# Pooled attention and a mish feed-forward: earlier placing of the first loads, the first hi/lo splits and the first mish

### What does this kernel compute?

```python
def _attn_ref(q, k, v):                       # q, k, v: 4 x 8 x 1152 x 64
    q_pool = q.reshape(B, H, S // 2, 2, D).mean(axis=3)
    scores = 1.0 / np.sqrt(D) * np.matmul(q_pool, k.transpose(0, 1, 3, 2))
    scores = scores - np.max(scores, axis=-1, keepdims=True)
    attn = np.exp(scores)
    attn = attn / (np.sum(attn, axis=-1, keepdims=True) + 1e-09)
    return np.matmul(attn, v)

def _moe_ref(x, w_in, w_out):                 # x: 2304 x 512, w_in: 512 x 2048
    h = x @ w_in
    sp = np.where(h > 20.0, h, np.log1p(np.exp(np.minimum(h, 20.0))))
    return (h * np.tanh(sp)) @ w_out

x = attn_out.transpose(0, 2, 1, 3).reshape(B * S // 2, H * D)
out = _moe_ref(x, w_in, w_out)
```

### What was edited?

Loads: ScalarE issues the first pair's queries and the second half of its keys, and SyncE the first half. For the following pairs SyncE issues the queries ahead of the keys. The first block of the next pair's keys is turned in step 1 of a pair and no longer in step 0 (K_AT). Splits: the first three w_in blocks are split in twelve parts of 128x256, one in every second step from 108 to 130 (ScalarE) and 109 to 131 (VectorE), and the first 512 tokens in eight parts of 128x256, in steps 136 to 143 (ScalarE) and 137 to 144 (VectorE); nothing of the kind is left in step 144 itself but the last token part on VectorE. The three w_in_hi blocks lie behind attention's buffers, and other buffers change places with them. Mish: the mish of group 0 and its split into g_hi and g_lo come in step 146, before the feed-forward's loop.

```diff
--- before.py
+++ after.py
@@ -54,7 +54,7 @@
     LAG = 4
     VISITS = [[(0, 2), (2, 4), (4, 6), (6, 8), (8, 9)], [(0, 3), (3, 5), (5, 7), (7, 9)]]
-    K_AT = [0, 2, 4]
+    K_AT = [1, 2, 4]
     Q_AT = [3, 5, 7]
@@ -156,6 +156,7 @@
         factor = place("factor", [PART, 2, 2])
         sums = place("sums", [PART, 4])
         recip = place("recip", [PART, 4])
+        attention_end = at[0]
         W_B = 4 * KT_N * GF * PART
@@ -172,8 +173,9 @@
         w_in_hi = [None] * NG
         x_hi = over("x_hi", [PART, KT_N, CH], F32R, X_B)
         x_lo = over("x_lo", [PART, KT_N, CH], F32R, X_B)
-        for n in range(3):
-            w_in_hi[n] = over(f"w_in_hi{n}", [PART, KT_N, GF * PART], F32R, W_B)
+        w_out_raw, w_out_lo, w_out_hi = [None] * NG, [None] * NG, [None] * NG
+        for n in range(5, NG):
+            w_out_hi[n] = over(f"w_out_hi{n}", [PART, GF, DM], F32R, W_B)
         o_sb = [over("o_sb0", [PART, DM], F32, 4 * DM, early_end)]
         spot[0] = probs_at
         t_sb = over("t_sb", [PART, GF * CH], F32, G_B)
@@ -182,7 +184,6 @@
         for n in range(3, NG):
             w_in_hi[n] = over(f"w_in_hi{n}", [PART, KT_N, GF * PART], F32R, W_B, pT_at[0])
         spot[0] = pT_at[0]
-        w_out_raw, w_out_lo, w_out_hi = [None] * NG, [None] * NG, [None] * NG
         def raw_and_lo(n, limit=None):
             w_out_lo[n] = place(f"w_out_lo{n}", [PART, GF, DM], F32R, spot[0])
@@ -192,8 +193,12 @@
             raw_and_lo(n, pT_at[1])
         for n in range(4, NG):
             raw_and_lo(n)
-        for n in range(NG):
+        for n in range(5):
             w_out_hi[n] = over(f"w_out_hi{n}", [PART, GF, DM], F32R, W_B)
+        assert spot[0] >= attention_end
+        for n in range(3):
+            w_in_hi[n] = over(f"w_in_hi{n}", [PART, KT_N, GF * PART], F32R, W_B)
         o_sb.append(over("o_sb1", [PART, DM], F32, 4 * DM))
         def ps(name, shape):
@@ -302,6 +307,27 @@
         HIDDEN_AT = [N_TILES, N_TILES + 2]
+        MISH_AT = N_TILES + 2
+        W_AT = [N_TILES - 36 + 2 * n for n in range(12)]
+        X_AT = [N_TILES - 8 + n for n in range(8)]
+        def w_piece(n):
+            return n // 4, n % 4
+        def x_piece(n):
+            return n // 2, slice(n % 2 * (CH // 2), (n % 2 + 1) * (CH // 2))
+        def x_parts(c):
+            return len(X_AT) + c
+        def w_in_parts(n):
+            return 4 * (n + 1) if n < 3 else 12 + n - 2
         def y_tiles(c):
             return tokens(c) // PART
@@ -327,28 +353,34 @@
             return 16 * sum(1 if c < B else 2 for j, (c, _) in enumerate(Y_TILES[:i]) if j % 2 == i % 2)
+        def load_k_half(eng, p, half):
+            own, other = half * HALF, (1 - half) * HALF
+            rows, shifted, t = slice(own, own + HALF), slice(other, other + HALF), KB // 2 + 1 - half
+            eng.dma_start(k_raw[rows, 0:t, 0, :], k_d[p, 0, rows, 0:t]).then_inc(k_loaded, 16)
+            eng.dma_start(k_raw[rows, 0:t, 1, :], k_d[p, 1, shifted, KB - t:KB]).then_inc(k_loaded, 16)
+            eng.dma_start(k_raw[rows, t:KB, 0, :], k_d[p, 1, shifted, 0:KB - t]).then_inc(k_loaded, 16)
+            eng.dma_start(k_raw[rows, t:KB, 1, :], k_d[p, 0, rows, t:KB]).then_inc(k_loaded, 16)
+        def load_q_pair(eng, p):
+            eng.dma_start(q_raw[:].rearrange("p a i x d -> p a (i x d)"), q_main_d(p)).then_inc(q_loaded, 16)
+            for h in range(2):
+                eng.dma_start(q_tail[h * TAIL:(h + 1) * TAIL].rearrange("p x d -> p (x d)"),
+                              q_tail_d(p, h)).then_inc(q_loaded, 16)
         block = ctx.enter_context(nc.Block())
         @block.sync
         def _(sp):
-            def load_k(p):
+            def load_k(p, halves=(0, 1)):
                 wait(sp, kp_full, 3 * p)
-                for half in range(2):
-                    own, other = half * HALF, (1 - half) * HALF
-                    rows, shifted, t = slice(own, own + HALF), slice(other, other + HALF), KB // 2 + 1 - half
-                    sp.dma_start(k_raw[rows, 0:t, 0, :], k_d[p, 0, rows, 0:t]).then_inc(k_loaded, 16)
-                    sp.dma_start(k_raw[rows, 0:t, 1, :], k_d[p, 1, shifted, KB - t:KB]).then_inc(k_loaded, 16)
-                    sp.dma_start(k_raw[rows, t:KB, 0, :], k_d[p, 1, shifted, 0:KB - t]).then_inc(k_loaded, 16)
-                    sp.dma_start(k_raw[rows, t:KB, 1, :], k_d[p, 0, rows, t:KB]).then_inc(k_loaded, 16)
+                for half in halves:
+                    load_k_half(sp, p, half)
             def load_q(p):
                 wait(sp, q_summed, p)
-                sp.dma_start(q_raw[:].rearrange("p a i x d -> p a (i x d)"), q_main_d(p)).then_inc(q_loaded, 16)
-                for h in range(2):
-                    sp.dma_start(q_tail[h * TAIL:(h + 1) * TAIL].rearrange("p x d -> p (x d)"),
-                                 q_tail_d(p, h)).then_inc(q_loaded, 16)
+                load_q_pair(sp, p)
             def load_v(p):
                 if p >= 2:
@@ -356,17 +388,16 @@
                 for h in range(2):
                     sp.dma_start(v_sb[p % 2][:, :, h, :], v_d[p, :, h]).then_inc(v_loaded[p % 2], 16)
-            load_k(0)
-            load_q(0)
+            load_k(0, (0,))
+            load_q(1)
             load_k(1)
-            load_q(1)
             load_v(0)
             load_v(1)
             for n in range(NG):
                 sp.dma_start(w_in_raw[:, n], w_in_d[n]).then_inc(w_in_loaded, 16)
             for p in range(2, PAIRS):
+                load_q(p)
                 load_k(p)
-                load_q(p)
                 if p > 2:
                     load_v(p - 1)
             load_v(PAIRS - 1)
@@ -560,13 +591,13 @@
                 tok = tokens(c)
                 per = 2 * 512 // tok
                 if c == 0:
-                    pe.wait_ge(w_in_lo_done, n + 1)
+                    pe.wait_ge(w_in_lo_done, w_in_parts(n))
                 if i < 2:
                     pe.wait_ge(exp_done, 2 * N_TILES)
                 else:
                     pe.wait_ge(mish_done, i - 1)
                 if n == 0:
-                    pe.wait_ge(x_lo_done, c + 1)
+                    pe.wait_ge(x_lo_done, x_parts(c))
                 dst = h_slot(i)
                 for j in range(per):
                     f = n * per + j
@@ -681,10 +712,19 @@
                 act.wait_ge(w_out_loaded[n], 16)
                 act.activation(w_out_hi[n][:], w_out_raw[n][:], ACT.Copy).then_inc(w_out_hi_done, 1)
+            def first_x_hi_part(n):
+                a, cols = x_piece(n)
+                act.wait_ge(x_done, 2 * HP)
+                act.activation(x_hi[:, a, cols], xT[:, a, cols], ACT.Copy).then_inc(x_hi_done, 1)
+            def first_w_in_hi_part(i):
+                n, a = w_piece(i)
+                act.wait_ge(w_in_loaded, 16 * NG)
+                act.activation(w_in_hi[n][:, a], w_in_raw[:, n, a], ACT.Copy).then_inc(w_in_hi_done, 1)
             def x_hi_part(c):
-                act.wait_ge(x_done, UNITS if c else 2 * HP)
-                if c:
-                    act.wait_ge(h_full, UNIT_AT[c - 1, units_of(c - 1) - 1] + 1)
+                act.wait_ge(x_done, UNITS)
+                act.wait_ge(h_full, UNIT_AT[c - 1, units_of(c - 1) - 1] + 1)
                 tok = tokens(c)
                 act.activation(x_hi[:, :, 0:tok], xT[:, :, c * CH:c * CH + tok], ACT.Copy).then_inc(x_hi_done, 1)
@@ -701,6 +741,8 @@
                     wait(act, stored[i % 2], stores_before(i))
                     act.activation(o_sb[i % 2][:], y_ps[tt][:], ACT.Copy).then_inc(y_read, 1)
+            load_q_pair(act, 0)
+            load_k_half(act, 0, 1)
             for i in range(3):
                 keep_keys(i)
             for i in range(3):
@@ -711,6 +753,10 @@
                 kind, i = prep_of(step - 1) if step else (None, 0)
                 if kind:
                     (keep_keys if kind == "keys" else keep_queries)(i)
+                if step in W_AT:
+                    first_w_in_hi_part(W_AT.index(step))
+                if step in X_AT:
+                    first_x_hi_part(X_AT.index(step))
                 if step < N_TILES:
                     exps(step, 0)
                     exps(step, 1)
@@ -721,18 +767,15 @@
                 for u, j in visits(step):
                     if j == len(VISITS[u % 2]) - 1:
                         keep_x(u)
-                if step == N_TILES:
-                    act.wait_ge(w_in_loaded, 16 * NG)
-                    x_hi_part(0)
-                    w_in_hi_part(0)
-                    w_in_hi_part(1)
-                    w_in_hi_part(2)
+                if step == MISH_AT:
+                    mish(0)
             for i in range(N_UNITS):
                 c, n = FFN_UNITS[i]
                 if n == units_of(c) - 1 and c + 1 < NCH:
                     x_hi_part(c + 1)
-                mish(i)
+                if i > 0:
+                    mish(i)
                 if c == 0:
                     if n + 3 < NG:
```

(28 more changed lines are left out.)

### What does the profiler show before the change?

One profiled execution on the slowest core, in us unless ns is written; L12 is line 12 of the kernel. 1 busy time (PEld: TensorE's weight loads), 2 busy tenths in 40 slices (PEclk: granted clock), 3 DMA queues, 4 the chain that ended last, 5 costly groups with the idle time before them and its releaser, 6 DMA issues.

```text
span 917.0 us, 19285 instructions
## 1 busy us (share of the span) xinstructions
PE 873.0 (95%) x7406; PEld 653.6 (71%) x7406; DVE 513.6 (56%) x1104; ACT 467.7 (51%) x1229; POOL 374.2 (41%) x340
## 2 busy tenths in 40 slices
PE   4989999999999999999996989999999999999998
PEld 3656666666667666666664778888888888888896
DVE  2979888888888888888898153322121112112210
ACT  3868878878788887788786152210012101100110
POOL 1688778877787778776876000000000000000000
PEclk9999999999999999999998999999999999999999
DMA  5902331133113321232010130000001000100010
GB/s 133 258 16 65 79 80 29 53 79 79 37 44 80 79 53 35 72 79 62 20 29 1 60 125 1 1 33 14 1 1 46 1 0 1 46 1 1 1 46 23
DMA packets 92314, 42.65 MB, mean 47 GB/s; under 512 B 77632, under 2 KB 83776, under 8 KB 92224
## 3 DMA queue, kind: packets, MB, share of 16 engines
q1 hardware_dynamic: 92224, 41.43, 16.9%
HBM read 36.70 MB, written 4.72 MB: 45 GB/s over the span
## 4 chain that ended last, share of the span: by engine, by line
PE 76%; DVE 10%; ACT 5%; issue 4%; SPq 4%; DMA 1%; POOL 1%; ACTq 0%; DVEq 0%
PE o_ps L553 13%; PE s_ps L473 10%; PE s_ps L577 7%; PE s_ps L578 7%; PE s_ps L579 7%; DVE neg_max L750 5%; PE ring L599 5%; PE ring L598 5%; PE ring L600 5%; PE ring L500 5%; DVE row_sum L760 3%; PE ring L529 3%; PE o_ps L598 2%; PE o_ps L599 2%; PE o_ps L600 2%
## 5 line engine op out<-in xcount | busy, mean ns | idle before, releaser
L422 POOL TENSOR_TENSOR probs<-probs,factor 128x1152 f32<-128x1152 f32 x144 | 303.6, 2108 | 11.3
L649 ACT ACTIVATE probs<-s_ps,neg_max 128x576 f32<-128x576 f32 x288 | 211.4, 741 | 81.2 <-DVE neg_max L750 79.9
L750 DVE TENSOR_REDUCE neg_max<-s_ps 128x1 f32<-128x576 f32 x288 | 205.1, 752 | 54.9 <-PE s_ps L473 54.2
L473 PE MATMUL s_ps<-kT,qT 64*128 64x288 f32 (+1 forms) x1280 | 204.3, 436 | 11.7 <-ACT probs L649 10.9
L793 DVE CAST g_hi<-t_sb 128x1024 fp32r<-128x1024 f32 x36 | 25.0, 694 | 269.4 <-PE ring L600 260.9
L553 PE MATMUL o_ps<-pT,v 128*64 128x320 f32 (+1 forms) x1152 | 171.4, 419 | 0.4 <-ACT xT L671 0.4
L695 ACT ACTIVATE t_sb<-s_ps 128x1024 f32<-128x1024 f32 x36 | 36.9, 1026 | 252.8 <-PE s_ps L579 251.4
L665 ACT ACTIVATE pT<-ring 128x512 f32<-128x512 f32 (+1 forms) x288 | 127.3, 442 | 30.5 <-PE ring L534 27.7
L473 PEld LDWEIGHTS s_ps<-kT,qT 64*128 64x128 f32 (+1 forms) x1280 | 114.6, 181 | 38.5 <-ACT probs L649 27.7
L577 PE MATMUL s_ps<-x_hi,w_in_hi 128*128 128x512 f32 (+1 forms) x320 | 119.2, 372 | 9.7 <-DVE w_in_lo L776 6.6
L500 PEld LDWEIGHTS ring<-ident,probs 64*128 64x128 f32 x2304 | 105.1, 139 | 24.4 <-issue 14.5
(11 more groups left out here) (52 smaller groups left out, 978.9 us busy)
## 6 DMA issues: line engine op xcount, KB each, us to landing
v<-in_v_dram SPq DMA_DIRECT2D x32, 288.0 KB, 4.1
q_raw<-in_q_dram SPq DMA_DIRECT2D x16, 512.0 KB, 3.9
k_raw<-in_k_dram SPq DMA_DIRECT2D x64, 80.0 KB, 2.7
k_raw<-in_k_dram SPq DMA_DIRECT2D x64, 64.0 KB, 2.6
w_in_raw<-in_moe_w_in_dram SPq DMA_DIRECT2D x8, 512.0 KB, 8.0
w_out_raw<-in_moe_w_out_dram SPq DMA_DIRECT2D x8, 512.0 KB, 5.3
out_dram<-o_sb SPq DMA_DIRECT2D x16, 256.0 KB, 2.3
q_tail<-in_q_dram SPq DMA_DIRECT2D x32, 32.0 KB, 3.3
```

Source lines behind the costliest of these rows:

```text
L422: pool.tensor_tensor(pieces, pieces, by, ALU.mult).then_inc(p_ready, 1)
L473: last = pe.matmul(dst, qT[p % 2][rows, q_cols(g, n)], kT[p % 2][rows, k_cols(g, half, j)], start=True, stop=True)
L649: act.activation(probs[r % N_P][:].rearrange("p (a c) -> p a c", a=2)[:, :, j * PW:(j + 1) * PW], scores_of(j), ACT.Exp, bias=neg_max[:, r ...
L750: dve.reduce_max(neg_max[:, r % 4, j:j + 1], scores_of(j), axis=AX.XY, negate=True).then_inc(max_done, 1)
```

### How fast was the old version?

| | |
|---|---|
| median of 3 runs | 918.14 us (915.7 to 920.14) |
| profiled execution, its own time / span of its profile | 918.8 us / 917.0 us |
| mean granted clock of TensorE | 0.993 |
| TensorE busy | 873.0 us (95%) |
| VectorE / ScalarE / GpSimd busy | 513.6 / 467.7 / 374.2 us |
| TensorE idle ahead of its score matmuls (L473), ended by the exponentials (L649) | 10.9 us over the span |
| GpSimd waits for the DMA of q_tail ahead of its query sums (L411), 100 to 490 us | 21.0 us in 12 waits |

### What was predicted before the run?

The prediction took TensorE, busy 95% of the span, to bound the kernel. Gains of 14.4 us (handover, mish, start) plus 3 us (queries ahead of keys) less 4.5 us (parts) made about 13 us: 905 us, range 899 to 911.5.

### Faster or slower?

Run time went down by 1.5%.

| | before | changed |
|---|---|---|
| median of the runs beside each other | 918.84 us (4 runs) | 904.22 us (4 runs, 903.87 to 905.79) |
| ratio, 95% interval | | 0.9849 (0.9821 to 0.9878) |
| span of the profiled execution | 917.0 us | 901.9 us |
| TensorE idle before scores, ended by the exponentials | 10.9 us | 13.4 us |

The changed kernel is 1.5% faster. On another chip, beside 7 runs of the kernel before (median 920.43 us), it took 904.38 us, a ratio of 0.9828 (0.9799 to 0.9857).

The account below looks back on a forecast made before the run.

Parts of the forecast that it names:

- The handover: TensorE at attention's end: the 6.64 us hole for the splits goes, and the slow-clock matmuls behind it give 2.8 us more.
- The mish: First mish beside the last values: removes 2.4 us of a 3.02 us TensorE hole, copies of the last x remaining.
- The parts in attention: Twenty VectorE parts ahead of the maxima: 4.5 us lost, some four w_in parts waiting up to 2.1 us for GpSimd.
- the way to the other side: All twenty parts wait out a 2.11 us multiply: 42 us against 17 us of gain, 943 us; chance of slower 0.03.
- The start: Kernel start: the 1.83 us wait for query sums goes and keys land perhaps 0.8 us sooner, 2.6 us gained.
- Queries ahead of keys: Attention's loads: ends most of GpSimd's 21.0 us of q_tail waits, so VectorE's sums are caught less often; 3 us gained.

### Why was the prediction right, and which of its terms were not?

**The main cause.** The change takes 15 us off a kernel of about 918 us (904.22 us measured, ratio 0.9849), and some 8 us of it, the parts' own cost taken off, stand at the handover from attention to the feed-forward. Before, TensorE stood 6.64 us there until the first tokens and three blocks of w_in were split, and then worked for several microseconds at a granted clock of 0.5, the lower of its two levels (1.2 GHz). With the splits done in parts during attention it doesn't wait at all and keeps the full clock. With only the splits put back whole, the hole was 6.65 us again, the slow matmuls behind it cost 2.27 us, and the kernel took 911.14 us. The rest is 2.43 us from the first mish and about 4.5 us from the loads.

**The handover, forecast 6.64 + 2.8 us.** Measured 6.72 + 2.63 us between the two traces. The step held in both parts. That the low clock goes with the hole is shown by the kernels that had one there: with only the tokens put back a hole of 5.61 us and a clock of 0.50 behind it, with the loads put back and the splits in parts no hole and no low clock. At the low clock the 512-column matmuls start 0.426 us apart (eight in 3.41 us, from 497.89 us, with the splits put back), and at the full one 0.228 us apart (sixteen in 3.64 us, from 493.25 us, in the changed kernel). By the Trainium skill, page "TensorE: Matmul & The Clock Gate", section "Wait — 56ns, not 53.3ns?", a 512-column matmul starts every 426.7 ns with the array cold and every 215.7 ns warm; the trace agrees at the low level and is some 5% longer at the high one.

**The mish, forecast 2.4 us.** Measured 2.43 us. ScalarE's table load of 1.28 us and the first mish of 1.03 us now run beside the second `hidden`, and of a wait of 3.02 us the 0.59 us for the copies of the last x are left. No run puts the mish back alone; the number rests on the two traces.

**The parts in attention, forecast as a loss of 4.5 us.** Mis-sized: they cost 1.1 us between the traces, and 1.28 us by the run without them. The mechanism was right. A two-operand instruction of VectorE that starts inside GpSimd's multiply waits for its end: in the changed kernel 66 of them started so, and none ended before the multiply did. Eleven of the twelve w_in parts and all eight token parts took 0.40 to 0.41 us, where I had put about 0.3, and one took 2.29 us. That one, and GpSimd's multiply beside it, in the changed kernel:

```profile
402.78 2.29 DVE L836 TENSOR_TENSOR w_in_lo<-w_in_raw,w_in_hi 128x256 fp32r<-128x256 f32 x1
...
402.68 2.11 POOL L453 TENSOR_TENSOR probs<-probs,factor 128x1152 f32<-128x1152 f32 x1
```

It started 0.10 us too late and waited the multiply out. I had counted four such parts. And even this one cost next to nothing: GpSimd lags once in each pair, behind its query sums, and some instruction of VectorE has to wait once then. Before it was a weighing of 128x2 that took 2.09 us; here the part took the wait over. The step into the fourteenth pair took 4.81 us, and 2.88 in the kernel without parts, and the next one 2.64 us for 4.38: 0.19 us more in both together. What makes the parts cheap is their place right behind the reciprocal, before GpSimd is released. With each part moved between the two maxima of its step the twenty cost 25.7 us more and the kernel took 930.11 us, some 27 us of the 42 with which the prediction had priced the way to the other side. The cheapness seems to hang on the order of the loads too: from the thirteenth pair to the last tile the kernel before, keys first and without parts, took 114.23 us, and the two kernels with keys first and parts 116.24 and 118.36 us, so there the parts cost 2.0 and 4.1 us (one trace each). The Trainium skill, page "SBUF — State Buffer", section "Who interferes with whom", says that a VectorE instruction with two SBUF inputs contends with a GpSimd instruction that reads SBUF, and calls the port pair that they share "an exclusive lock". The trace agrees: 2.29 us in place of 0.41, ending behind the multiply's end (405.07 against 404.79 us).

**The start, forecast 2.6 us.** The first maximum came 3.10 us sooner in the profiled execution, and 1.90 to 2.56 us sooner (14.21 to 14.87 us for 16.77) in the five others with this start. The size was about right, the way was not. The keys landed no earlier (8.58 against 8.56 us, where I had counted 0.8 us): ScalarE had to issue the three query loads ahead of its four key loads, the last of them ended at 5.09 us, and the data took until 8.44 us. The gain is the queries, which TensorE no longer waits for: it turns them at 10.52 and not at 12.54 us. The other 1.1 us came behind that, to the first scores (0.5) and the first maximum (0.6), in an execution whose nine query turns took 1.62 us for 2.12 or 2.13 in the five others. Nor is it a term that adds to the sum, as the next point shows.

**Queries ahead of keys, forecast 3 us through GpSimd's waits.** This step failed. The prediction took 21.0 us of GpSimd's waits for q_tail in the middle of attention as a cause of TensorE's idle time. They are all gone in the changed kernel, and the ten pairs from the third on take 30.04 us each where they took 29.99; with only that order put back, the waits were 20.6 us again and the pairs took 29.94 us. TensorE's idle before scores even rose, from 10.9 to 13.4 us. GpSimd caught up within the pair either way: in the kernel before, the landing at 314.19 us released it, and at 324.62 us it stood waiting for VectorE again. Only beside the parts did the order help: from the thirteenth pair to the last tile the changed kernel took 115.3 us, and 116.24 and 118.36 us in the two kernels with keys first and the same parts (one trace each). Over the whole way from the third pair to the last tile that is 1.5 and 1.9 us, about half of the 3.

The main gain of the order stands at one place, early in the second pair, where the loads of the third pair queue behind the eight w_in blocks on SyncE. There TensorE waits for GpSimd's multiply, which waits for the query sums of the third pair, which wait for the DMA. The rows of GpSimd, before, changed, and with only the order of the later pairs' loads put back:

```profile
44.61 2.51 POOL L411 TENSOR_TENSOR q_sum<-q_raw 128x512 f32<-128x512 f32 x2 [4.31 <-DMA q_tail<-in_q_dram]
...
40.12 2.55 POOL L442 TENSOR_TENSOR q_sum<-q_raw 128x512 f32<-128x512 f32 x2 [2.43 <-DMA q_tail<-in_q_dram]
...
44.36 2.48 POOL L442 TENSOR_TENSOR q_sum<-q_raw 128x512 f32<-128x512 f32 x2 [7.14 <-DMA q_tail<-in_q_dram]
```

This landing sets when the third pair begins: 77.31, 72.35 and 78.50 us. In the five executions with the queries first the third pair begins 32.2 to 32.4 us behind it. A faster start only lengthens the wait in front of it, and can do worse. The run with the order put back reached its first maximum 1.9 us sooner than the kernel before, and its sums landed 0.25 us sooner, and yet its third pair began 1.2 us later. TensorE stood 6.09 us there, where it had stood 2.91 before and 1.45 in the changed kernel, and in the ten microseconds from 45 us its clock was 0.54 and 0.50; before, one window of five microseconds fell to 0.66, and in the changed kernel none. From the landing to the third pair it took 34.1 us for 32.7 before. Two executions of the changed kernel began the second pair at 40.83 and 38.84 us and the third at 72.35 and 72.68 us. So the forecast 2.6 + 3 us for the loads came to 4.96 us at the third pair, of which the ten pairs behind it gave back 0.51. That the sum came near is luck, for the larger of its two terms was put at the wrong place.

**The sum.** 13 us were forecast. Between the traces it is 6.72 + 2.63 (handover) + 2.43 (mish) + 4.96 (loads) - 0.51 (ten pairs) - 1.10 (parts) = 15.13 us. The difference is mainly the parts, which I had made 3.4 us too dear, less 1.2 us that the loads fell short.

### What carries over to other kernels?

Work that stands in front of a phase can be spread over the phase before, but it can be worth little by halves: with the tokens alone left whole, 5.61 of 6.65 us of the hole stayed. Where two engines exclude each other, place the extra instruction behind the one that releases the other engine: the same parts cost 1.3 us there and some 27 us in the middle of the step. And before a wait of an engine off the critical path is counted as a gain, compare the period of the loop it stands in, and look for the next fixed point in time (here the landing of a load) that will swallow a faster start.

### What did the runs show that I had not expected?

- Eight loads of 512 KB ahead in SyncE's queue hold the loads behind them: the third pair's queries were issued from 28.79 us in the changed kernel and from 40.33 before, 11.5 us apart, and landed 4.5 us apart (40.12 and 44.61 us). A single issue took up to 2.27 us there (q_tail, at 30.24 us), and 0.61 to 0.77 us for the keys at the start.
- A stretch of about 10 us at a granted clock of 0.50 in the first pair came in one profiled execution of the changed kernel and not in another. It delayed the second pair by 2 us and the third not at all.
- The kernels with the keys ahead of the queries vary more from run to run: with only that order put back 905.99 to 912.12 us, the kernel before on the same chip 915.34 to 923.06 us, and the changed kernel there 904.19 to 905.06 us. Why is not shown.
